# Linear attention in pairs of chunks ahead of two MLPs, on one core

**Profile.** The page is one execution under the profiler, slowest core; times in us unless marked ns, Lnnn a source line. Parts: engine busy times, 40 slices in busy tenths (PEclk is TensorE's granted clock), DMA queues, the critical chain, the costliest instruction groups (busy, mean ns, idle before and its releaser), DMA issues.

```text
span 595.1 us, 9230 instructions
## 1 busy us (share of the span) xinstructions
PE 578.9 (97%) x3566; PEld 555.4 (93%) x3566; DVE 360.2 (61%) x472; ACT 307.6 (52%) x533; POOL 173.3 (29%) x187
## 2 busy tenths in 40 slices
PE   7986899999999999999999999999999999999997
PEld 6875899999999999999999999998888999999886
DVE  3587555557634675867345778668773666667332
ACT  1444566764423776745326655565444555555321
POOL 2557244200031545000132454420050554530000
PEclk9998899999999999999999999999999999999999
DMA  8891122341220222322211322224121522223202
GB/s 310 287 332 53 36 72 72 80 133 36 72 70 6 84 78 55 100 78 64 72 37 37 82 70 62 71 77 121 53 71 43 171 70 72 72 72 106 72 0 106
DMA packets 24219, 52.83 MB, mean 89 GB/s; under 512 B 1776, under 2 KB 1904, under 8 KB 24176
## 3 DMA queue, kind: packets, MB, share of 16 engines
q1 hardware_dynamic: 24176, 52.25, 28.8%
HBM read 49.09 MB, written 3.15 MB: 88 GB/s over the span
## 4 chain that ended last, share of the span: by engine, by line
PE 94%; DVE 2%; issue 1%; ACT 1%; DMA 1%; POOL 0%; SPq 0%; DVEq 0%; POOLq 0%
PE bank L461 39%; PE bank L411 16%; PE bank L413 16%; PE bank L414 16%; PE bank L385 2%; PE bank L379 1%; PE bank L354 1%; DMA arena<-attn_in 1%; PE bank L364 1%; DVE arena L799 1%; ACT arena L624 1%; PE bank L502 0%; DVE x_lo L699 0%; DVE arena L817 0%; ACT x_hi L553 0%
## 5 line engine op out<-in xcount | busy, mean ns | idle before, releaser
L411 PE MATMUL bank<-x_hi,w_hi 128*128 128x384 f32 x560 | 187.2, 334 | 0.0
L414 PE MATMUL bank<-x_hi,w_lo 128*128 128x384 f32 x560 | 187.1, 334 | 0.0
L413 PE MATMUL bank<-x_lo,w_hi 128*128 128x384 f32 x560 | 187.1, 334 | 0.0
L690 DVE TENSOR_TENSOR w_lo<-raw,w_hi 128x512 fp32r<-128x512 f32 (+2 forms) x148 | 147.3, 1012 | 53.5 <-ACT w_hi L534 53.3
L944 POOL TENSOR_TENSOR raw<-raw 128x256 f32<-128x256 f32 x40 | 31.1, 776 | 324.0 <-DMA raw<-w 324.0
L534 ACT ACTIVATE w_hi<-raw 128x512 fp32r<-128x512 f32 (+2 forms) x148 | 108.9, 763 | 17.9 <-PE bank L414 10.2
L411 PEld LDWEIGHTS bank<-x_hi,w_hi 128*128 128x128 f32 x560 | 105.1, 188 | 0.1
L413 PEld LDWEIGHTS bank<-x_lo,w_hi 128*128 128x128 f32 x560 | 105.1, 188 | 0.1
L414 PEld LDWEIGHTS bank<-x_hi,w_lo 128*128 128x128 f32 x560 | 105.1, 188 | 0.0
L564 ACT ACTIVATE g_hi<-arena 128x768 fp32r<-128x768 f32 x56 | 47.5, 848 | 103.6 <-PE bank L461 103.6
L725 DVE TENSOR_TENSOR g_lo<-arena,g_hi 128x768 fp32r<-128x768 f32 x56 | 55.5, 991 | 74.6 <-ACT g_hi L564 74.6
(11 more groups left out here) (70 smaller groups left out, 601.5 us busy)
## 6 DMA issues: line engine op xcount, KB each, us to landing
raw<-w SPq DMA_DIRECT2D x68, 512.0 KB, 3.7
arena<-attn_in SPq DMA_DIRECT2D x24, 512.0 KB, 6.1
out<-x SPq DMA_DIRECT2D x1, 1536.0 KB, 8.0
out<-x SPq DMA_DIRECT2D x6, 256.0 KB, 2.0
arena<-tables SPq DMA_DIRECT2D x1, 518.0 KB, 5.3
arena<-tables SPq DMA_DIRECT2D x1, 256.0 KB, 8.6
ident<-ident_in SPq DMA_DIRECT2D x1, 64.0 KB, 10.6
gain<-gain_in SPq DMA_DIRECT2D x1, 2.0 KB, 10.8
```

The costliest lines, as they stand in the source:

```text
L411: pe.matmul(dst, w_hi[q][:, w], x_hi[:, x], start=start and kk == 0, stop=False, skip_group_check=True)
L413: pe.matmul(dst, w_hi[q][:, w], x_lo[:, x], start=False, stop=False, skip_group_check=True)
L414: mm = pe.matmul(dst, w_lo[q][:, w], x_hi[:, x], start=False, stop=kk == 1, skip_group_check=True)
L690: dve.tensor_tensor(w_lo[q % 3][:, dst], src, w_hi[q % 3][:, dst].bitcast(F32), ALU.subtract)\
```

**Starting point.**

| | before |
|---|---|
| time, median of 3 runs | 599.92 us (599.78 to 600.32) |
| the profiled execution: its own time / span of the trace | 596.87 us / 595.1 us |
| TensorE, VectorE, ScalarE, GpSimd busy | 97%, 61%, 52%, 29% |
| share of TensorE in the chain of waits | 94% |
| first group, `sum_x` on VectorE: L712, L713, L716, L720 | 0.96, 1.80, 2.07, 1.48 us |
| `split_x` on ScalarE (L553), each | 0.83 us |
| state on VectorE, each of two halves (L817) | 0.42 us |
| scale k / scale q on GpSimd (L930 / L938), each | 1.10 / 1.35 us |
| weight sums on GpSimd (L944, L946, L948, L950), each | 0.81 to 1.13 us |

**Computes.**

```python
for t in range(S):                       # attention with a decaying state, per batch and head
    state = gamma * state + einsum('bhd,bhe->bhde', k[:, :, t], v[:, :, t])
    y[:, :, t] = scale * einsum('bhd,bhde->bhe', q[:, :, t], state)
x = y.transpose(0, 2, 1, 3).reshape(1536, 512)
h = x @ w_in                             # 512 -> 2048
x = (h * sigmoid(1.702 * h)) @ w_out     # 2048 -> 512
xn = x / sqrt(mean(x * x) + 1e-6) * rms_g
x = (silu(xn @ w_gate) * (xn @ w_val)) @ w_out2
```

**Change tried.** The loop over chunks goes by two. On TensorE the four products stand in the order scores of both, state products of both, outputs from the state of both, outputs from the chunk of both; before, the scores and state products of chunk a + 1 stood ahead of the outputs of chunk a. The first loads are in pairs, and the first weights are asked for after chunk 4 and not after chunk 7. For the first group the upper parts are made in another sequence (`UPPER`), two of the three weight parts of the first unit are lowered during the attention, and the split and the lowering of T4 come after it. The weights' sums of the first unit are made by GpSimd between the pairs.

```diff
+UPPER = {True: (B11, B21, B22, T3, T1, T2, T4), False: (B11, B21, T1, T2, B22, T3, T4)}
...
 # sync: loads
-            for a in range(SLOTS):
+            for a in range(0, SLOTS, 2):
                 load(a)
+                load(a + 1)
                 if a == 0:
                     sp.dma_start(table[:, 0:T_Q], tables[:, 0:T_Q]).then_inc(table_in[0], 16)
                 load_kv(a)
-                if a == 1:
+                load_kv(a + 1)
+                if a == 0:
                     sp.dma_start(table[:, T_Q:T_ALL], tables[:, T_Q:T_ALL]).then_inc(table_in[1], 16)
...
-                if a in (7, 9):
-                    load_weights((a - 7) // 2)
+                if a in (4, 9):
+                    load_weights(0 if a == 4 else 1)
...
 # tensor: scores_and_kv is cut into scores and new_products, outputs into from_state and from_chunk
-            scores_and_kv(0)
-            for a in range(STEPS):
-                if a + 1 < STEPS:
-                    scores_and_kv(a + 1)
-                outputs(a)
+            for a in range(0, STEPS, 2):
+                scores(a)
+                scores(a + 1)
+                new_products(a)
+                new_products(a + 1)
+                from_state(a)
+                from_state(a + 1)
+                from_chunk(a)
+                from_chunk(a + 1)
...
 # scalar: the body of the loop is cut into copy_y and decay_state
-                for c in {3: (B11,), 4: (B21,), 7: (T1,), 8: (T2, B22), 9: (T3,), 10: (T4,)}.get(a, ()):
-                    split_x(0, c)
-                if a == 10:
-                    split_w(0, 0)
-            split_w(0, 1)
-            split_w(0, 2)
+            for a in range(0, STEPS, 2):
+                if a == 4:
+                    split_x(0, B11)
+                    split_x(0, B21)
+                elif a == 6:
+                    split_w(0, 0)
+                    split_x(0, B22)
+                elif a == 8:
+                    split_x(0, T3)
+                    split_x(0, T1)
+                    split_w(0, 1)
+                elif a == 10:
+                    split_x(0, T2)
+                    split_w(0, 2)
+                decay_state(a)
+                decay_state(a + 1)
+                copy_y(a)
+                copy_y(a + 1)
+            split_x(0, T4)
...
 # vector
-            masked(0)
-            for a in range(STEPS):
-                if a + 1 < STEPS:
-                    masked(a + 1)
-                if a % CHUNKS < CHUNKS - 1:
-                    new_state(a)
+            for a in range(0, STEPS, 2):
+                masked(a)
+                new_state(a)
+                masked(a + 1)
+                if (a + 1) % CHUNKS < CHUNKS - 1:
+                    new_state(a + 1)
                 if a == 4:
                     lower_x(0, B11)
-                elif a == 5:
                     lower_x(0, B21)
                 elif a == 6:
+                    lower_w(0, 0)
                     sum_x(0, T1)
-                elif a == 7:
+                elif a == 8:
                     sum_x(0, T2)
                     lower_x(0, T1)
-                elif a == 8:
+                    lower_w(0, 1)
+                elif a == 10:
                     lower_x(0, T2)
                     lower_x(0, B22)
-                elif a == 9:
                     lower_x(0, T3)
                     sum_x(0, T4)
-                elif a == 10:
-                    lower_x(0, T4)
-                    lower_w(0, 0)
+                    lower_w(0, 2)
...
 # gpsimd
-            for a in range(1, STEPS):
-                if a % CHUNKS > 0:
-                    decay_q(a)
-                if a + 1 < STEPS and (a + 1) % CHUNKS < CHUNKS - 1:
-                    decay_k(a + 1)
+            for a in range(0, STEPS, 2):
+                for b in (a, a + 1):
+                    if b % CHUNKS > 0:
+                        decay_q(b)
+                for b in (a + 2, a + 3):
+                    if b < STEPS and b % CHUNKS < CHUNKS - 1:
+                        decay_k(b)
+                if a in (4, 6):
+                    weight_sum(0, a - 4)
+                    weight_sum(0, a - 3)
```

More of the change, by code:

```diff
@@ L343, in _, with scores @@
         def _(pe):
-            def scores_and_kv(a):
-                par, r, m = a % 2, a % SLOTS, state_at(a)
-                q, k, v = slot[r][:, 0:512], slot[r][:, 512:1024], slot[r][:, 1536:2048]
+            def scores(a):
+                par, r = a % 2, a % SLOTS
+                q, k = slot[r][:, 0:512], slot[r][:, 512:1024]
                 pe.wait_ge(qk_in[r], 16 * (a // SLOTS) + 16)
@@ L356, in scores_and_kv, with new_products @@
                 mm.then_inc(scores_done, 1)
+            def new_products(a):
+                r, m = a % SLOTS, state_at(a)
+                v = slot[r][:, 1536:2048]
                 pe.wait_ge(kv_in[r], 16 * (a // SLOTS) + 16)
@@ L367, in scores_and_kv, with from_state @@
                     mm.then_inc(kv_done, 1)
[L369 to L372, removed]
+            def from_state(a):
+                par, x = a % 2, cross_at(a)
                 if a >= 2:
                     pe.wait_ge(y_copied, a - 1)
-                if cross:
+                if a % CHUNKS > 0:
                     pe.wait_ge(q_decayed, x + 1)
@@ L381, in outputs, with from_chunk @@
                     mm.then_inc(cross_done, 1)
+            def from_chunk(a):
+                par = a % 2
+                v = slot[a % SLOTS][:, 1536:2048]
                 pe.wait_ge(probs_done, 2 * a + 2)
@@ L387, in outputs @@
                                        prob[par][:, 512 * h + P * p:512 * h + P * p + P],
-                                       start=not cross and p == 0, stop=True, skip_group_check=True)
+                                       start=a % CHUNKS == 0 and p == 0, stop=True, skip_group_check=True)
                 mm.then_inc(y_done, 1)
@@ L612, in _, with decay_state @@
             act.wait_ge(table_in[0], 16)
-            for a in range(STEPS):
[L614 to L621, removed]
+            def decay_state(a):
+                m = state_at(a)
+                if a % CHUNKS < CHUNKS - 2:
                     act.wait_ge(state_done, m + 1)
@@ L626, in _, with copy_y @@
                     ins.then_inc(state_decayed, 1)
-                for c in {3: (B11,), 4: (B21,), 7: (T1,), 8: (T2, B22), 9: (T3,), 10: (T4,)}.get(a, ()):
-                    split_x(0, c)
-                if a == 10:
-                    split_w(0, 0)
-            split_w(0, 1)
-            split_w(0, 2)
+            def copy_y(a):
+                g, c = chunk_of(a)
+                act.wait_ge(y_done, a + 1)
+                dst = x32[g][:, :].rearrange("p (d h k t) -> p d h k t", d=2, h=2, k=2)
+                act.activation(dst[:, :, c // 3, :, cols(c % 3, CHUNK)],
+                               gate[a % 2][:, :].rearrange("p (d k t) -> p d k t", d=2, k=2),
+                               ACT.Copy).then_inc(y_copied, 1)
+            for a in range(0, STEPS, 2):
[3 more added lines that the diff above has]
+                elif a == 6:
+                    split_w(0, 0)
+                    split_x(0, B22)
[11 more added lines that the diff above has]
+            split_x(0, T4)
             for p, (layer, _) in enumerate(PHASES):
@@ L697, in lower_x @@
             def lower_x(i, c):
-                dve.wait_ge(x_hi_done, 7 * i + c + 1)
+                dve.wait_ge(x_hi_done, 7 * i + UPPER[i == 0].index(c) + 1)
                 dve.tensor_tensor(x_lo[:, cols(c, OPERAND)], operand_of(PHASES[i][1], c),
@@ L854, in _ @@
                         c22(n - 1)
-                    lower_w(r, 1)
+                    if n > 0:
+                        lower_w(r, 1)
+                    else:
+                        lower_x(0, T4)
                     if j > 0 and is_val(n - 1):
                         gate_tile(n - 1, 2)
-                    lower_w(r, 2)
+                    if n > 0:
+                        lower_w(r, 2)
                     if j > 0 and is_val(n - 1):
@@ L939, in decay_q, with weight_sum @@
                     .then_inc(q_decayed, 1)
-            def weight_sums(r):
+            def weight_sum(r, k):
                 s1, a11, a12, a21, a22, s2, s4 = (raw[r % 2][:, cols(k, 256)] for k in range(7))
[L943 to L950, removed]
+                if k == 0:
+                    pool.wait_ge(raw_in[r % 2], 16 * (r // 2) + 16)
+                    pool.tensor_tensor(s1, a21, a22, ALU.add).then_inc(w_sums, 1)
+                elif k == 1:
+                    pool.wait_ge(w_sums, sums_at[r] + 1)
+                    pool.tensor_tensor(s2, s1, a11, ALU.subtract).then_inc(w_sums, 1)
+                elif k == 2:
+                    pool.wait_ge(w_sums, sums_at[r] + 2)
+                    pool.tensor_tensor(s4, a12, s2, ALU.subtract).then_inc(w_sums, 1)
+                else:
+                    pool.wait_ge(w_sums, sums_at[r] + 1)
```

(12 more changed lines are left out.)

**After the run.** New time over old: 0.9889, so faster.

| | before | after |
|---|---|---|
| time, median | 599.85 us (4 runs, 599.25 to 600.32) | 592.08 us (4 runs, 591.32 to 594.35) |
| ratio to before, 95% interval | | 0.9889 (0.9863 to 0.9914) |
| profiled execution: own time / span | 596.87 / 595.1 us | 591.32 / 589.5 us |
| first hidden product starts at (timeline) | 64.69 us | 58.36 us |
| from there to the end of the span | 530.4 us | 531.1 us |

The change is faster by 7.8 us of the medians, 5.6 us of the two profiled executions. In the profiled executions all of it lies ahead of the hidden products: they begin 6.3 us earlier, and what follows takes 0.7 us longer.

What follows compares the result with a forecast made beforehand. First 65 us not held by one engine: TensorE to 41 us, then waits among VectorE and ScalarE; later TensorE-bound. Attention 10 us earlier, less 2 us taken back, is 8 us off 599.9: 591.8 us, range 588.0 to 596.8.

Steps and rivals of the forecast that it cites:

- It gives VectorE and ScalarE two chunks' products to work on: Attention: VectorE and ScalarE work on two chunks' products while TensorE does the next kind; about 3 us per pair free.
- A pair takes 7.6 us: Attention on TensorE: two chunks' products, at 3.81 us a chunk back to back, take 7.6 us.
- First pair ends near 17 us: Start of attention: the first pair waits for both chunks' loads and the second table, ending near 17 us.
- 2 us of stalls behind it: Later pairs: near 4 us of VectorE work in the pairs from chunks 6 and 8 stalls TensorE 1 us each.
- The attention ends near 55 us, 10 us earlier: End of attention: five pairs of 7.6, less 2.3 for left-out products, plus 2 of stalls, end near 55 us.
- 2 us taken back by the split of T4 ahead of the first copy: After attention: ScalarE's split of T4 precedes the first hidden product's copy and waits for VectorE's last sum; costs 2 us.
- Everything later unchanged: From the hidden products on: everything is TensorE-bound and only moves earlier, unchanged.
- The way to a slower result: Last three pairs: extras hold each next mask, TensorE falls to half clock; 12 us back and more, 603 us; chance 0.04.

**Why the time came out as forecast, and not for the reason given.**

The forecast of 8 us off, 591.8 us, was met: 592.08 us. That it was met so closely is luck in part, as the sum at the end of this section shows. The main cause of the gain is the order of work on VectorE. In the kernel before, three lowerings and one sum of the first MLP operand stood in VectorE's list between the masks of the last chunks of the attention, though TensorE needs them only after the attention, and they had to wait for ScalarE's splits there. The change puts them behind the last mask, and does the first weights earlier, so that the list behind the last mask stays short. With just these two moves (the split and lowering of T4 go behind the attention with the first), and chunks one at a time as before, the kernel took 589.29 us, 0.9849 of before (0.9816 to 0.9882). The lowerings and the sum moved alone gave 595.17 us, the weights alone 600.03 us, where the kernel before took 599.0 us beside them (597.7 us beside the first): the weights are worth nothing until the other work stands behind the mask, and then about 6 us.

The Trainium skill, "PSUM — Partial Sum Buffer", section "Engine vs sequencer instructions", says that the queues of ScalarE, VectorE and GpSimd are strictly first in, first out. The trace before agrees: a mask whose scores were done at 46.1 us began at 52.36 us, when two lowerings ahead of it were through; for 2.08 us of that VectorE stood idle, as the first of them waited for ScalarE.

Point by point:

- *"It gives VectorE and ScalarE two chunks' products to work on"*: this step failed. It credited the pairs, named first, with keeping the helpers at work. The pairs without the new places took 603.00 us, slower than before (1.0063, 1.0042 to 1.0083); the new places without pairs took 590.41 us. The forecast was right that conversions stood between the masks and states of the kernel before, and it listed the conversions "between pairs" and the early weights as well; but its sum has no term for the work that moves behind the last mask, which is what counted.
- *A pair takes 7.6 us*: mis-sized. Equal products side by side take 6.97 us for a pair. Five pairs are 3 us shorter by that; but taking the order apart again left the time at 591.09 us, so the time does not show it.
- *First pair ends near 17 us*: 17.98 us. TensorE waited for both chunks' inputs, and the granted clock was 0.83 over 10 to 20 us.
- *2 us of stalls behind it*: the worst mis-sized term. From 17.98 us, five pairs of 6.97 less two state products (0.54 each) and one product from the state (0.99) are 32.8 us; they took 40.45 us, so 7.7 us of stalls. The trace shows four waits of TensorE in it, 6.1 us together: 1.30 us for a load, 2.19 and 1.56 us for GpSimd's scaling of q, and 1.08 us for VectorE's state. For its 2 us the forecast looked at VectorE alone. The two longest waits end with a scaling of q (L970) that stands in GpSimd's list behind the first weights' sums (L977 to L987), which the change puts between the pairs; the second is named "issue", but TensorE starts when the first of the two scalings ends, at about 46.26 us (rows below). Ahead of the first of these sums GpSimd had waited for a load that took 9.04 us to land; without the loads of chunks 4 to 11 the attention ended 3.2 us earlier in the trace. What the place of the sums costs by itself no run shows.
- *The attention ends near 55 us, 10 us earlier*: it ended at 58.4, 6.3 us earlier.
- *2 us taken back by the split of T4 ahead of the first copy*: right in mechanism, mis-sized for the changed kernel: the gap before the third hidden product is 0.52 us there. It was 3.92 us where the weights were not lowered early.
- *Everything later unchanged*: 0.7 us longer, most of it that gap of 0.52 us.
- *The way to a slower result* (extras hold the masks, half clock): it did not come about in the changed kernel, whose profiled execution ran at the full clock from 20 us on. With the pairs and the old places it came about in part, and that kernel took 603.00 us. Four operations held the mask, and TensorE waited 5.24 us; but the clock fell behind that wait, in the last pair and the first hidden products (0.75 of full over 50 to 60 us, 0.67 over 60 to 70), not over most of three pairs, and 3.29 us more went to a wait for the first weights, which the forecast did not name. That the time is the very number named is luck.

The two waits on GpSimd, from the timeline after:

```profile
36.50 0.73 POOL L980 TENSOR_TENSOR raw<-raw 128x256 f32<-128x256 f32 x1
37.20 1.27 POOL L970 TENSOR_TENSOR arena<-arena 128x512 f32<-128x512 f32 x1
38.72 1.13 PE L385 MATMUL bank<-arena 128*128 128x128 f32 x8 [2.19 <-POOL arena L970]
...
44.32 0.73 POOL L987 TENSOR_TENSOR raw<-raw 128x256 f32<-128x256 f32 x1
45.01 2.50 POOL L970 TENSOR_TENSOR arena<-arena 128x512 f32<-128x512 f32 x2
46.38 2.36 PE L385 MATMUL bank<-arena 128*128 128x128 f32 x16 [1.56 <-issue]
```

So the sum was right partly by errors that cancel: 10 less 2 stood for 6.3 less 0.7 in the profiled executions. Those differ by 5.6 us and the medians by 7.8, since the profiled execution lay 3.0 us under the median for the kernel before and 0.8 us for the changed one. Which part of the kernel before ran faster in its profiled execution is open.

**What to carry to other kernels.**

Look in an in-order engine's list for work that nobody needs until later, standing ahead of an operation that the critical engine waits for; move it behind the last such operation, and then check what comes first behind it, since a list that is too long there gives the gain back. Test the parts of a bundled change one by one and together: here one part was harmful alone, one worthless alone, and one was worth half until joined by the worthless one. A wait on several things is put to one of them in the profile; see which engine ended just before the wait did.

**What the runs showed of the hardware.**

VectorE's operations with two inputs from SBUF (neither of them a bank) took up to about twice as long while GpSimd worked. With the pairs and the old places GpSimd (POOL) was idle during the first of two sums and most of the second:

```profile
37.79 0.96 DVE L734 TENSOR_TENSOR t<-x 128x768 f32<-128x768 f32 x1
...
38.66 0.95 DVE L735 TENSOR_TENSOR x<-x 128x768 f32<-128x768 f32 x1
...
39.33 1.19 POOL L949 TENSOR_TENSOR arena<-arena 128x512 f32<-128x512 f32 x1 [2.97 <-DMA arena<-attn_in]
```

With the new places and no pairs, GpSimd was at work beside the same two sums:

```profile
38.03 2.00 POOL L950 TENSOR_TENSOR arena<-arena 128x512 f32<-128x512 f32 x1
38.82 2.02 DVE L722 TENSOR_TENSOR t<-x 128x768 f32<-128x768 f32 x1
39.98 1.76 POOL L942 TENSOR_TENSOR arena<-arena 128x512 f32<-128x512 f32 x1
40.76 1.79 DVE L723 TENSOR_TENSOR x<-x 128x768 f32<-128x768 f32 x1
41.70 1.98 POOL L950 TENSOR_TENSOR arena<-arena 128x512 f32<-128x512 f32 x1
```

The sums take 2.02 and 1.79 us instead of 0.96 and 0.95, GpSimd's scalings of q (L950) 2.00 and 1.98 us instead of about 1.27, and its scaling of k (L942) 1.76 instead of 1.04: both pay. The five rows fill 5.65 us (38.03 to 43.68); their times alone add up to 5.5 (1.27 + 0.96 + 1.04 + 0.95 + 1.27), so the two engines took about as long as if they had worked by turns. So a duration read from a row depends on what the other engine does then. The Trainium skill, "SBUF — State Buffer", section "Who interferes with whom", says that a VectorE instruction with two SBUF inputs contends with a GpSimd instruction that reads SBUF; these rows agree.

Equal small products side by side were shorter: the state products of a chunk 0.54 us and not 0.61, those from the state 0.99 and not 1.09. Two chunks took 6.97 us with four changes from one kind of product to the next, and 7.62 with eight: some 0.16 us for a change, as an estimate from these two. And executions of one kernel differ with the granted clock: the changed kernel took 591.32 us at a mean of 0.997 and 594.35 us at 0.988.
